# First unit's x and states asked for behind the fifth slices of weights, its scores and transposed scores behind folds 4 to 7

### Which function is being tuned?

```python
def _attn_ref(x, state):                      # x (8, 8, 512, 64), state (8, 8, 32, 64)
    scale = 1.0 / np.sqrt(D)
    scores = scale * np.matmul(x, state.transpose(0, 1, 3, 2))
    a = softmax(scores)                       # exp of the shifted scores over sum + 1e-9
    xread = np.matmul(a, state)
    scores2 = scale * np.matmul(state, x.transpose(0, 1, 3, 2))
    a2 = softmax(scores2)
    sread = np.matmul(a2, x)
    return np.concatenate([xread, sread], axis=2)

# tokens: (8 * 544, 512)
a = x @ w1; b = x @ w2                        # 512 -> 1024
x = (a * b @ w3) @ w_out                      # 1024 -> 1024 -> 512
h = x @ w_in                                  # 512 -> 2048
out = (h * np.clip(h + 3.0, 0.0, 6.0) / 6.0) @ w_out2
```

### What was edited?

The transfers of x (1 MB) and of the transposed states (four small ones) of the first unit are asked for after the slice of w_out for fold 4, where they were asked for after that for fold 2. The steps 0 to 3 of the first unit, which stood behind folds 2, 3, 4 and 5, stand behind folds 4, 5, 6 and 7, on all engines. Steps 4 to 11 stay where they are.

```diff
                 if f < FOLDS - 1:
                     yield "piece", 2 * f
                     yield "piece", 2 * f + 1
-                for i in {2: (0,), 3: (1,), 4: (2,), 5: (3,), 8: (4,), 9: (5,), 10: (6,), 11: (7,),
+                for i in {4: (0,), 5: (1,), 6: (2,), 7: (3,), 8: (4,), 9: (5,), 10: (6,), 11: (7,),
                           12: (8, 9), 13: (10, 11)}.get(f, ()):
                     yield "step", i
@@
             load_to("wp", 0)
             load_states(0)
-            load_to("wout", 2)
+            load_to("wout", 4)
             sp.wait_ge(zeroed, 1)
             load_x(0)
             load_states_of(0)
```

### What did one profiled run look like?

One profiled execution on the slowest core, in us unless ns is written; L12 is line 12 of the kernel. 1 busy time (PEld: TensorE's weight loads), 2 busy tenths in 40 slices (PEclk: granted clock), 3 DMA queues, 4 the chain that ended last, 5 costly groups with the idle time before them and its releaser, 6 DMA issues.

```text
span 1189.4 us, 17368 instructions
## 1 busy us (share of the span) xinstructions
PE 1179.2 (99%) x6244; PEld 981.3 (82%) x6244; DVE 771.2 (65%) x1042; ACT 558.7 (47%) x882; POOL 222.1 (19%) x327
## 2 busy tenths in 40 slices
PE   9999999999999999999999999999999999999998
PEld 6677777777878788988888888888888888888887
DVE  5675646475777863475589656798457994568732
ACT  6774535343342421245655456554555544554432
POOL 0000000056888899550000000000000000000000
PEclk9999999999999999999999999999999999999999
DMA  9966453557777655757775776757767667665697
GB/s 315 355 214 192 128 176 127 170 170 238 261 254 255 252 202 224 273 197 246 194 254 190 236 223 193 256 190 227 231 190 248 201 222 231 194 202 195 206 316 292
DMA packets 159532, 265.83 MB, mean 223 GB/s; under 512 B 20960, under 2 KB 47584, under 8 KB 157408
## 3 DMA queue, kind: packets, MB, share of 16 engines
q1 hardware_dynamic: 141760, 247.66, 64.5%
q10 hardware_dynamic: 17696, 17.17, 4.1%
HBM read 196.61 MB, written 68.16 MB: 223 GB/s over the span
## 4 chain that ended last, share of the span: by engine, by line
PE 95%; DVE 2%; ACT 1%; issue 1%; ACTq 0%; DMA 0%; SPq 0%; DVEq 0%
PE upper L1518 25%; PE acc L1407 15%; PE upper L1419 14%; PE acc L1534 10%; PE upper L1534 7%; PE acc L1540 5%; PE upper L1540 4%; PE acc L1390 3%; PE upper L1295 2%; PE upper L1573 2%; PE upper L1587 2%; PE upper L1346 1%; PE upper L1429 1%; PE upper L1336 1%; PE upper L1355 1%
## 5 line engine op out<-in xcount | busy, mean ns | idle before, releaser
L1518 PE MATMUL upper<-xc,ring 128*128 128x512 f32 x1344 | 305.7, 389 | 0.1
L1518 PEld LDWEIGHTS upper<-xc,ring 128*128 128x128 f32 x1344 | 251.9, 188 | 52.5 <-ACT x2a L929 0.3
L1407 PE MATMUL acc<-mid,wb 128*128 128x512 f32 (+1 forms) x864 | 202.7, 382 | 0.3 <-DVE mid L1124 0.3
L1419 PE MATMUL upper<-at,sw 128*128 128x512 f32 x768 | 191.7, 395 | 0.0
L1176 DVE SCALAR_TENSOR_TENSOR slot<-keep,slot 128x1024 fp32r<-128x1024 f32 x112 | 136.8, 1222 | 70.5 <-ACT slot L916 70.4
L1407 PEld LDWEIGHTS acc<-mid,wb 128*128 128x128 f32 x864 | 154.0, 188 | 33.7 <-issue 4.1
L916 ACT ACTIVATE slot<-keep 128x1024 fp32r<-128x1024 f32 x112 | 118.3, 1059 | 125.0 <-PE acc L1540 69.8
L1419 PEld LDWEIGHTS upper<-at,sw 128*128 128x128 f32 x768 | 141.1, 188 | 33.0 <-issue 3.4
L1534 PE MATMUL acc<-ring,slot 128*128 128x512 f32 x512 | 128.1, 392 | 0.0
L1112 DVE TENSOR_TENSOR left<-left,upper 128x512 f32<-128x512 f32 (+1 forms) x72 | 47.2, 655 | 91.5 <-PE upper L1419 79.5
L1534 PEld LDWEIGHTS acc<-ring,slot 128*128 128x128 f32 x512 | 92.3, 189 | 16.7
(11 more groups left out here) (138 smaller groups left out, 1482.7 us busy)
## 6 DMA issues: line engine op xcount, KB each, us to landing
ring<-combos SPq DMA_DIRECT2D x512, 256.0 KB, 2.9
combos<-comb_out SPq DMA_DIRECT2D x64, 512.0 KB, 3.3
raw<-sw_scratch SPq DMA_DIRECT2D x232, 64.0 KB, 2.2
sw_scratch<-stage_a ACTq DMA_DIRECT2D x39, 256.0 KB, 4.5
xR<-in_x SPq DMA_DIRECT2D x8, 1024.0 KB, 6.5
x_scratch<-ystage SPq DMA_DIRECT2D x8, 1024.0 KB, 4.8
xT<-in_x_t SPq DMA_DIRECT2D x7, 1024.0 KB, 7.1
sw_scratch<-stage_b ACTq DMA_DIRECT2D x25, 256.0 KB, 3.9
```

The costliest lines, as they stand in the source:

```text
L1407: last = pe.matmul(acc[:, o, 0:cols], w, r, start=m == 0 and i == 0, stop=m == MA - 1 and i == 2)
L1419: last = pe.matmul(bank, w, r, start=g == 0 and i == 0, stop=g == G - 1 and i == 2)
L1518: last = pe.matmul(bank, w, r, start=fresh and k == 0 and nth == 0, stop=k == 1 and nth == 2, skip_group_check=True)
```

### How long did it take before?

| what | before |
|---|---|
| time, median of 3 | 1191.3 us (1191.25 to 1191.37) |
| the profiled execution: its time, its span | 1192.35 us, 1189.4 us |
| TensorE busy | 1179.2 us, 99% of the span |
| VectorE, ScalarE busy | 771.2 us, 558.7 us |
| TensorE waits on other engines, 0 to 60 us | 2.0 us at the start, 0.8 us and 0.7 us |
| busy share of the DMA engines, 0:10, 10:20, 20:30, 30:40 us | 0.75, 1.06, 0.98, 0.91 |
| granted clock | 0.999 |

### Faster or slower?

About level: a run takes 0.28% more time than it did.

The changed kernel takes 1195.12 us (median of 20 runs) against 1191.28 us (20 runs) before: a ratio of 1.0028, 95% interval 1.0022 to 1.0035, slower by 3.3 us by the ratio (the medians differ by 3.8 us, as the spread is wider after the change). Of the prediction (1190.5 us, 1189.5 to 1192.0) neither the side nor the size held, and its rival at 1192.1 us was too low as well.

The account below looks back on a forecast made before the run. The prediction took TensorE as the limit in the first 80 us, where the change acts. Its sum was 1191.3 - 0.43 - 0.41 = 1190.5 us, between 1189.5 and 1192.0.

Parts of the forecast that it names:

- its rival at 1192.1 us: x's transfer delays fold 4's first-layer slice, then fold 5's conversions: 1.62 us on TensorE, 1192.1 us; chance 0.05 slower by over 0.2%.
- Six buffers and ScalarE's slack should absorb that: At x's later place, x competes with more weight and scratch traffic; expected to be absorbed, with no cost in the sum.
- Gain one: Ahead of fold 1: without x beside it the second w_out slice can land sooner, worth at most 0.43 us.
- Gain two: Between folds 7 and 8: the last moved step's transposes, 0.41 us, hidden where TensorE idled 0.70 us for folded weights.
- named as a few tenths: Moved VectorE work behind fold 7 may push fold 9 by a few tenths; it has about as much slack.
- TensorE stood still in two places: In the first 80 us TensorE waits for others only 0.77 us before fold 1 and 0.70 us before fold 8.

### Why was the prediction wrong?

**The main cause.** With x (1 MB) and the four state transfers asked for after the fifth slice of w_out, the first-layer slice of fold 4 stands behind them in SyncE's queue, in microseconds in which slices and scratch stores fill the DMA engines even without x (busy share 1.04 from 16 to 28 us in the kernel before). It lands about 8 us after its request (7.7 us in one profile of the changed kernel, 8.1 us in the other), and ScalarE waits 4.28 and 4.68 us for it. In ScalarE's program the copies that free the banks of the next pieces stand behind that slice, so they come late too, and TensorE stands still for 2.09 us and then 0.41 us in one profile, and for 2.46 us in the other. With the transfers' request put back and the steps left late the kernel took 1.0001 times the time before (0.9992 to 1.0010); the whole change took 1.0028. With x asked for early and the state transfers alone late, the slice was asked for nearly as late (17.45 against 17.93 us), but it landed after 4.4 us, and ScalarE waited 0.20 us. A second transfer of x behind the first made ScalarE's wait 7.72 us and added 4.4 us to the time of the changed kernel (1198.74 against 1194.30 us). How much of the lateness is the order in the one queue, and how much the DMA engines' being full, isn't parted: with the slice asked for ahead of x it landed after 5.7 us, and the wait moved to the next slice behind x; x in another engine's queue was not tried.

**"Six buffers and ScalarE's slack should absorb that": the step that failed.** The prediction saw that x would compete with more traffic and put it down as absorbed. The profile before had two numbers against it. The first is the busy share of the DMA engines where x now is. In the kernel before x was asked for at 6.48 us and had landed 6.7 us later, so from 16 us on none of the traffic is x's (a stretch's start and end in us, busy times, then granted clock, DMA busy share and GB/s):

```profile
16.00:28.00 12.00, 12.00 (x71) 7.80 (x70) 7.80 (x15) 9.37 (x19) 0.00 (x0) 1.00 1.04 370
```

With a share of 1.04 at 370 GB/s no room was left for another megabyte there. The second is ScalarE's slack. It had waited 1.62 us for the first-layer slice behind x, and the copies behind that slice ended only 1.0 us before the pieces of fold 2 began (16.50 to 17.48 us). A wait 2.7 to 3.1 us longer could not vanish in that. Slices and copies then delayed TensorE, where the prediction had put this term at nothing.

**The other side was named, at less than half its size.** The prediction's rival was this very path, the late first-layer slice of fold 4. It was priced as the old 1.62 us of ScalarE's wait, all of it on TensorE, 1192.1 us in all, with a chance of 0.05 for a time that is slower by over 0.2%. ScalarE's wait became 4.28 to 4.68 us, and a second term was missing altogether. In the profile with 2.46 us of idle time the granted clock fell to 0.50 right behind it, and the pieces and scores took 3.42 us where they take 1.93, 1.49 us more. Of these, about 0.4 us would have been a wait for the conversions of fold 5 at full clock too, so the low clock moved fold 5 by about 1.0 us. The sum for that profile is 2.46 + 1.49 - 0.4, about 3.5 us, and TensorE's rows there stand 3.5 us later at the pieces of fold 9 than in the kernel before (50.77 against 47.27 us), although fold 1 began 0.3 us sooner; these 0.3 us stand in no one place. The span is longer by 3.2 us (1192.6 against 1189.4), the measured time by 3.4 us (1194.30 against 1190.93).

**The two parts look worth more together than singly.** With x alone late the time rose by a factor of 1.0009 (1.0000 to 1.0019), with the states alone by 1.0005 (0.9996 to 1.0013), with both by 1.0028 and 1.0030. x alone left TensorE idle for 1.09 and 0.72 us at full clock; the states add 1.2 us to the slice's landing. That the fall of the clock makes the sum steeper fits these numbers: with x alone late one run of 12 was under a mean clock of 0.999 (1196.21 us), with both late 11 of 20. But only one profile of each part alone was seen, and the intervals don't exclude a plain sum (0.0019 and 0.0013 at their upper ends, against 0.0028).

**Gain one, the wait ahead of fold 1 (0.43 us): not to be told.** The prediction expected the second w_out slice to land sooner with x gone from beside it. In the two profiles of the changed kernel ScalarE still waited for it, 0.33 and 0.50 us against 0.43 us before, and TensorE's wait ahead of fold 1 was 0.86 and 0.36 us against 0.77 us. ScalarE also waited 1.20 us for the states ahead of it, 0.40 us before. Over all the profiles fold 1 began at 10.69, 10.35 and 11.07 us with x early and at 10.34 to 10.70 us in the five with x late, so a gain of a few tenths can't be told from the spread.

**Gain two, the transposes hidden ahead of fold 8 (0.41 us): right in the rows, not shown in the time.** The pieces and transposes of fold 7 took 1.50 us to the start of fold 8 (40.84 to 42.34). In the kernel before the pieces and the wait took 1.67 us there and the transposes 0.41 us at their old place, so 0.58 us are saved. Fold 9 began 0.20 us later behind fold 8 than before (4.40 against 4.20 us from start to start), which the prediction had named as a few tenths and left out of its sum. The net is 0.38 us. By time it lies inside the interval of the kernel with only the steps late.

**What stays open.** A wait of 0.75 us (0.48 us in the second profile) ahead of late pieces at 124 us, which the kernel before did not have there, was not looked into. Of the 2.46 us that the first profile had lost at the pieces of fold 9 (49.73 against 47.27 us), 1.4 us are left in the span; small idle times near 522, 1152 and 1155 us that the kernel before had are missing there, and the runs don't say why. In one of the 11 runs with the transfers put back and the steps late (1195.01 us), ScalarE waited 3.44 us for the first-layer slice behind x and TensorE 1.23 and 1.38 us; the other ten runs (1190.7 to 1192.6 us) have no trace, so why that one lost isn't known. The prediction's reading that TensorE stood still in two places in the first 80 us leaves out a third, 0.25 us at 72 us; it is in both kernels, so nothing hangs on it.

### What carries over to other kernels?

A large transfer that nobody needs yet is not free where it stands ahead of small ones in the same queue: ask what is queued behind it, and by when that must land. Asking later is only of use where the DMA engines have room then; look at their busy share at the new place, in a stretch that the moved transfer has no part in. And price a new idle time of TensorE with the clock that it may cost behind it, not by its length alone.

### What did the runs show of the hardware that was not expected?

Behind an idle time of 2.46 us the granted clock fell to 0.50; behind one of 2.09 us, at nearly the same place, and behind one of 1.51 us, with the slice ahead of x, it did not. Behind two idle times of 1.23 and 1.38 us with 0.96 us of pieces between them, in the kernel with the transfers put back, it fell as well.

While x was in transit at its late place, the rate of the DMA engines dropped for more than a microsecond. Busy tenths and GB/s from 14 to 28 us in slices of 0.35 us, with x alone late:

```profile
DMA  9999998979456999999999999999999999999999
GB/s 337 366 351 392 377 354 211 395 217 64 129 164 263 336 322 357 331 339 372 389 410 398 404 392 410 392 398 442 360 363 392 389 395 386 395 404 404 375 395 389
```

and with the states alone late:

```profile
DMA  9999999999999999999999899999999999999999
GB/s 407 375 401 392 389 395 395 407 378 421 382 374 357 368 346 381 357 365 325 336 380 304 275 386 380 404 366 377 383 436 369 375 398 357 345 383 392 383 389 345
```

In the first, the three slices from 17.15 to 18.2 us moved 64, 129 and 164 GB/s, 119 on average where the stretch around has about 380: some 0.7 of 1.05 us lost. From 17.5 to 18.55 us the engines were busy for 4 to 6 tenths. The first profile of the changed kernel has the like at the same place (76 to 140 GB/s); in the second pair of rows here, with the four transfers of small rows and no x, the rate never falls under 275. So the small rows alone did not bring it. But neither is it bound to x's late place: with the slice of fold 4 ahead of a late x the rate stayed at 234 GB/s and more, and in the kernel whose state transfers alone are late it fell to 139 GB/s for a slice of 0.35 us at 7.1 us, just behind the early x. What makes it was not tried.
